# Linear attention with experts and a max MLP: turned keys and receptances multiplied in PSUM, masks over two banks, the selection behind the prefix scan

## What was changed

- **PSUM.** Banks 0 and 1 become one tensor `turn_banks`, banks 2 and 3 one tensor `score_banks`, so that an operation can span two banks.
- **Keys and receptances.** ScalarE's copies to k_t and r_t are gone, and these tiles too. `keys_of` and `receptance_of` read the turned values from two banks at once. ScalarE takes only w; `taken` counts two a pair.
- **Masks.** One predicated copy a half over both heads; `masked` counts two a pair.
- **Order of VectorE.** `keys_of(n+1)` stands between the masks of n. The own-sum of n+2 stands behind `suffix_of(n+2)`. For pair 0 the keys stand ahead of the prefix scan.
- **GpSimd.** The selection for n+1 waits for the prefix scan of n+1; its first product waits for the first prefix scan.
- **Waits of TensorE.** Turn k waits for the copy of w out of the same bank, turn w for the key multiply that reads these banks.
- **to_rows** is filled by ScalarE, right after its first copies of w.

```diff
@@ PSUM
-        bank = [ctx.enter_context(nc.psum_tensor(f"bank{i}", [P, 512], F32)) for i in range(8)]
+        turn_banks = ctx.enter_context(nc.psum_tensor("turn_banks", [P, 2, 512], F32))
+        score_banks = ctx.enter_context(nc.psum_tensor("score_banks", [P, 2, 512], F32))
+        bank = [turn_banks[:, 0], turn_banks[:, 1], score_banks[:, 0], score_banks[:, 1]] + [
+            ctx.enter_context(nc.psum_tensor(f"bank{i}", [P, 512], F32)) for i in range(4, 8)]
@@ GpSimd
+            pool.wait_ge(prefix_ok, 1)
+            own_products(0)
             pool.wait_ge(suffix_ok, 2)
-            own_products(0)
             own_times_u(0)
...
                     own_times_u(n + 2)
+                pool.wait_ge(prefix_ok, n + 2)
                 own_diagonal(n + 1)
@@ ScalarE
-            take(0, "w")
-            take(0, "k")
+            take(0)
+            act.wait_ge(consts, 1)
+            act.wait_ge(rows_clear, 1)
+            for i in range(2):
+                rows = slice(64 * i, 64 * i + D)
+                act.copy(to_rows[rows, :, D * i:D * (i + 1)],
+                         ident[rows, rows].unsqueeze(1).broadcast_to([D, PAIRS, D])).then_inc(emb_ready, 1)
...
             act.wait_ge(zeroed, 4)
-            take(0, "r")
             total_of(0)
-            take(1, "w")
+            take(1)
             for n in range(ALL):
                 key_rows_of(n)
-                if n + 1 < ALL:
-                    take(n + 1, "k")
                 if n + 2 < ALL:
-                    take(n + 2, "w")
+                    take(n + 2)
                 if n:
                     tokens_of(n - 1, 1)
                 if n + 1 < ALL:
-                    take(n + 1, "r")
                     spread_of(n)
@@ VectorE
+            def turned_half(banks):
+                return banks[:, :, 0:HALF * P].rearrange("q x (c t) -> q x c t", c=HALF)
+
             def keys_of(n):
                 dve.wait_ge(suffix_ok, n + 1)
-                dve.wait_ge(taken, k_turns(n))
+                dve.wait_ge(turned, k_turns(n))
...
-                dve.tensor_tensor(key_s[:, n % 2], k_t[:, n % 2], products[:, n % 2, 0, :, 1:P + 1], ALU.mult
+                dve.tensor_tensor(key_s[:, n % 2].rearrange("q (x c) t -> q x c t", x=2), turned_half(turn_banks),
+                                  products[:, n % 2, 0, :, 1:P + 1].rearrange("q (x c) t -> q x c t", x=2), ALU.mult
                                   ).then_inc(key_ok, 1)
...
-                for i in range(2):
-                    dve.copy_predicated(score[:, n % 2, HALF * h:HALF * (h + 1), i],
-                                        later[:, :, :].bitcast(I32),
-                                        bank[2 + i][:, 0:HALF * P].rearrange("q (c t) -> q c t", c=HALF)).then_inc(masked, 1)
+                dve.copy_predicated(score[:, n % 2, HALF * h:HALF * (h + 1)].rearrange("q c i t -> q i c t"),
+                                    later[:, :, :].bitcast(I32).unsqueeze(1).broadcast_to([P, 2, HALF, P]),
+                                    turned_half(score_banks)).then_inc(masked, 1)
@@ TensorE, turn_raw
-                    if name == "r":
-                        if n and x == 0:
-                            pe.wait_ge(masked, 4 * n)
-                    elif s >= 2:
-                        pe.wait_ge(taken, s - 1)
+                    if name == "r" and n:
+                        pe.wait_ge(masked, 2 * n)
+                    if name == "k":
+                        pe.wait_ge(taken, 2 * n + x + 1)
+                    if name == "w" and n:
+                        pe.wait_ge(key_ok, n)
```

More of the change, by code:

```diff
@@ L650, in after, with take @@
                 act.wait_ge(act_seq, seq[0])
-            def take(n, name):
-                if name == "w" and n >= 2:
+            def take(n):
+                if n >= 2:
                     act.wait_ge(prefix_ok, n - 1)
-                if name == "k" and n >= 2:
-                    act.wait_ge(key_ok, n - 1)
-                if name == "r" and n >= 2:
-                    act.wait_ge(rec_ok, n - 1)
                 if n == 0:
@@ L661, in take @@
                 for x in range(2):
-                    act.wait_ge(turned, turn_no(n, name, x) + 1)
-                    src = bank[x + (2 if name == "r" else 0)][:, 0:HALF * P].rearrange("q (c t) -> q c t", c=HALF)
-                    half = slice(HALF * x, HALF * (x + 1))
-                    dst = (k_t if name == "k" else r_t)[:, n % 2, half] if name != "w" else \
-                        decay[:, n % 2, 1:].rearrange("q (c t) -> q c t", c=CH)[:, half, 0:P]
-                    act.copy(dst, src).then_inc(taken, 1)
+                    act.wait_ge(turned, turn_no(n, "w", x) + 1)
+                    act.copy(decay[:, n % 2, 1:].rearrange("q (c t) -> q c t", c=CH)[:, HALF * x:HALF * (x + 1), 0:P],
+                             bank[x][:, 0:HALF * P].rearrange("q (c t) -> q c t", c=HALF)).then_inc(taken, 1)
             def total_of(n):
@@ L722, in _ @@
             act.activation(emb_s[:, 2:3], emb_s[:, 1:2], ACT.Sqrt).then_inc(emb_root, 1)
-            take(0, "w")
-            take(0, "k")
+            take(0)
[5 more added lines that the diff above has]
+                         ident[rows, rows].unsqueeze(1).broadcast_to([D, PAIRS, D])).then_inc(emb_ready, 1)
+            act.wait_ge(emb_turned, 1)
+            for i in range(2):
+                rows = slice(64 * i, 64 * i + D)
+                act.copy(to_rows[rows, :, PW:], bank[7][rows, 0:PAIRS * E].rearrange(
+                    "q (p e) -> q p e", p=PAIRS)).then_inc(emb_ready, 1)
             act.wait_ge(zeroed, 4)
-            take(0, "r")
             total_of(0)
-            take(1, "w")
+            take(1)
             for n in range(ALL):
                 key_rows_of(n)
-                if n + 1 < ALL:
-                    take(n + 1, "k")
                 if n + 2 < ALL:
-                    take(n + 2, "w")
+                    take(n + 2)
                 if n:
@@ L932, in embeddings @@
                 dve.tensor_scalar(emb_in[:, :], emb_in[:, :], emb_s[:, 7:8], None, ALU.mult).then_inc(emb_unit, 1)
[L934 to L945 removed]
             def suffix_of(n):
[L948 removed]
+                dve.wait_ge(taken, 2 * (n + 1))
                 if n >= 2:
```

45 lines of the change are left out of this document (17 added, 28 removed).

## The program it belongs to

```python
for t in range(S):
    kt, vt, rt, wt = (k[:, :, t], v[:, :, t], r[:, :, t], w[:, :, t])
    cur = np.einsum('bhd,bhe->bhde', u[None] * kt, vt)
    y[:, :, t] = np.einsum('bhd,bhde->bhe', rt, state + cur)
    state = wt[:, :, :, None] * state + np.einsum('bhd,bhe->bhde', kt, vt)
...
expert_idx = np.argmax(logits, axis=1)          # logits = xn @ en.T / tau
out[mask] = gate_w[mask, None] * (np.maximum(x[mask] @ w1[e], 0.0) @ w2[e])
...
h = np.maximum(np.maximum(x @ w1, x @ w2), x @ w3)
return (h @ w_out).astype(np.float32)
```

## Baseline

| | us |
|---|---|
| median of 3 runs (lowest, highest) | 758.86 (757.75, 759.08) |
| the profiled execution | 756.63 |
| its span | 754.9 |
| PE busy in the span | 704.2 (93%) |
| DVE busy | 427.8 (57%) |
| ACT busy | 301.8 (40%) |
| POOL busy | 128.7 (17%) |

### One profiled run, no edit

One profiled execution on the slowest core, in us unless ns is written; L12 is line 12 of the kernel. 1 busy time (PEld: TensorE's weight loads), 2 busy tenths in 40 slices (PEclk: granted clock), 3 DMA queues, 4 the chain that ended last, 5 costly groups with the idle time before them and its releaser, 6 DMA issues.

```text
span 754.9 us, 12856 instructions
## 1 busy us (share of the span) xinstructions
PE 704.2 (93%) x4778; PEld 631.0 (84%) x4778; DVE 427.8 (57%) x647; ACT 301.8 (40%) x642; POOL 128.7 (17%) x120
## 2 busy tenths in 40 slices
PE   6798897888589999999999999999999999999995
PEld 6687786777479999999999998898888988989885
DVE  7899999998676666564544545324324333242231
ACT  4466665665365765553443443202112022021110
POOL 4742443341152220000000000020010100201102
PEclk9999999999699999999999999999999999999999
DMA  8966675561177555434334320010000000100001
GB/s 177 198 146 132 133 153 123 122 176 33 31 214 227 175 175 169 144 87 143 106 86 142 105 63 1 0 43 1 11 33 1 32 10 1 43 0 11 32 0 43
DMA packets 148680, 66.44 MB, mean 88 GB/s; under 512 B 119560, under 2 KB 146320, under 8 KB 148624
## 3 DMA queue, kind: packets, MB, share of 16 engines
q1 hardware_dynamic: 131024, 51.13, 26.9%
q0 software_dynamic: 3072, 9.54, 4.0%
q10 hardware_dynamic: 14528, 5.03, 2.5%
HBM read 56.14 MB, written 9.54 MB: 87 GB/s over the span
## 4 chain that ended last, share of the span: by engine, by line
PE 78%; DVE 10%; issue 8%; POOL 1%; DMA 1%; SPq 1%; ACT 0%; DVEq 0%; POOLq 0%
PE bank L1377 23%; PE bank L1379 23%; PE bank L1378 23%; PE bank L1422 3%; PE bank L1477 2%; DVE score L1001 2%; PE bank L1489 1%; DVE bank L1008 1%; DVE products L954 1%; PE bank L1558 1%; DVE rec_s L985 1%; DVE state L1017 1%; PE bank L1409 1%; PE bank L1432 1%; DMA x_got<-x_tokens,slot_tok 1%
## 5 line engine op out<-in xcount | busy, mean ns | idle before, releaser
L1377 PE MATMUL bank<-bh,mh 128*128 128x512 f32 x324 | 127.4, 393 | 0.0
L1379 PE MATMUL bank<-bh,ml 128*128 128x512 f32 x324 | 126.7, 391 | 0.0
L1378 PE MATMUL bank<-bl,mh 128*128 128x512 f32 x324 | 125.7, 388 | 0.0
L635 POOL DMA_INDIRECT out_dram<-o_put,slot_tok x24 | 25.2, 1051 | 438.8 <-DVE o_put L1347 438.8
L1356 DVE TENSOR_TENSOR g<-bank,g 128x512 f32<-128x512 f32 x36 | 24.9, 692 | 122.6 <-ACT g L882 122.6
L1298 DVE SCALAR_TENSOR_TENSOR hl<-bank,hh 128x432 fp32r<-128x432 f32 x64 | 38.8, 607 | 73.2 <-ACT hh L835 71.8
L1379 PEld LDWEIGHTS bank<-bh,ml 128*128 128x128 f32 x324 | 60.6, 187 | 14.3
L882 ACT COPY g<-bank 128x512 f32<-128x512 f32 x36 | 21.1, 587 | 127.0 <-PE bank L1379 127.0
L1378 PEld LDWEIGHTS bank<-bl,mh 128*128 128x128 f32 x324 | 60.8, 188 | 13.1
L1377 PEld LDWEIGHTS bank<-bh,mh 128*128 128x128 f32 x324 | 60.9, 188 | 12.4
L1377 PE MATMUL bank<-xh,w1h 128*128 128x432 f32 x192 | 70.5, 367 | 0.5 <-DVE xl L1258 0.5
(11 more groups left out here) (200 smaller groups left out, 1385.2 us busy)
## 6 DMA issues: line engine op xcount, KB each, us to landing
w_raw<-in_moe_w_dram SPq DMA_DIRECT2D x77, 384.0 KB, 3.3
raw_w<-in_w_dram SPq DMA_DIRECT2D x32, 144.0 KB, 3.4
raw_r<-in_r_dram SPq DMA_DIRECT2D x32, 144.0 KB, 3.0
vals<-in_v_dram SPq DMA_DIRECT2D x32, 144.0 KB, 3.0
x_tokens<-x_rows ACTq DMA_DIRECT2D x32, 144.0 KB, 2.9
raw_k<-in_k_dram SPq DMA_DIRECT2D x30, 144.0 KB, 3.3
w_raw<-in_moe_w_out_dram SPq DMA_DIRECT2D x3, 384.0 KB, 3.2
w_more<-in_moe_w_dram SPq DMA_DIRECT2D x2, 384.0 KB
```

The source lines that it names most:

```text
L635: pool.indirect_dma_start(out=out, out_offset=bass.IndirectOffsetOnAxis(ap=slot_tok[:, n:n + 1], axis=0), in_=o_put[:, n % SB, :], in_offs ...
L1377: pe.matmul(dst, sh, mh_, start=first, stop=False)
L1378: pe.matmul(dst, sh, ml_, start=False, stop=False)
L1379: return pe.matmul(dst, sl_, mh_, start=False, stop=last)
```

## On the chip

Run time went down by 1.7%.

| | before, us | after, us |
|---|---|---|
| median of 4 runs (lowest, highest) | 758.97 (757.75, 759.35) | 745.07 (743.85, 746.83) |
| profiled execution, its span | 756.63, 754.9 | 744.16, 742.4 |

The ratio is 0.9828, with a 95% interval of 0.9812 to 0.9844: 13.9 us faster in the medians, 12.5 in the two profiled executions. The forecast was 745.6.

A forecast was written before the change was run, and what follows sets the result against it. VectorE was taken to set the attention loop's pace, 10.56 us an iteration. The loop's 151.32 becomes 139.65, 11.7 saved, plus 1.5 at the beginning and 0.1 at the end: 13.3 off 758.86 gives 745.6 us, range 739 to 749.

The forecast's parts named there:

- 5: New TensorE waits in the attention loop: 0.3 us for the key multiply before turn w; iteration from 10.56 to 9.6.
- 6: Extra VectorE work of the token logits in the attention loop: 1.75 us for each of three groups.
- 7: Beginning: copies moved to ScalarE and GpSimd's first product starting elsewhere bring the start of pair 1 1.5 us earlier.
- 8: End, after the scores of pair 15: two masks end 0.07 us earlier each on TensorE's chain, 0.1 gained.
- 1: Selection behind the prefix scan: removes 1.00 us of every slowed scan, with some 0.15 to spare before the suffix scan.
- rival A: In the loop the selection meets the suffix scan: about 0.55 us an iteration, 7.7 in all, time 753; chance 0.10.
- 2: Keys and receptances multiplied straight from PSUM in the loop: 0.96 us for 768 elements, no price taken.
- 3: Masks over two banks: two copies of 384 elements become one of 768, about 0.98 us; nothing start to start.
- The bound of 0.80 above: Upper limit on the price of a multiply over two PSUM banks: 0.80 us more, from the scan's two cycles an element.
- D: Rival: two-bank operations in the loop run at half rate, 0.80 us more each, iteration 12.3, time 781; chance 0.06.
- C: Rival: two-bank operations cost 0.1 to 0.2 us each, 0.2 to 0.5 an iteration, time 748 to 752; chance 0.08.
- 4: New order on VectorE in the loop, own-sum and key multiply moved: its work sums to 9.11 us an iteration.

The follow-up runs named there:

- sel_only: The kernel before with one wait added, so that GpSimd's selection waits for the prefix scan, and nothing else; 752.55 us, ratio 0.9915.
- sel_early: The changed kernel with one wait taken out, so that GpSimd's selection no longer waits for the prefix scan; 751.66 us, ratio 0.9918.
- own_between: The changed kernel with the own-sum of n+1 back between the first mask and the key multiply; 744.43 us, ratio 0.9820.
- mask_split: The changed kernel with its masks split again, one predicated copy a head from one bank each; 745.05 us, ratio 0.9807.
- best: The changed kernel with two swaps in TensorE's order and 7 instead of 4 fillers behind each of the four first gathered tiles; 742.38 us, run again 740.84.
- fill: The changed kernel with TensorE's two swaps and 12 fillers behind each of the first three gathered tiles, 7 behind the last; 741.72 us.

## Review

### Why the prediction was right

**The bound** was read rightly: the loop gave 11.68 us where 11.7 were forecast. That agreement is partly luck, see 5 and 6. So is that of the whole: beginning and end missed in opposite ways (7 and 8), and the profiled execution gained 12.5 where 13.3 were forecast; the median still came out at 745.1 because it lay only 0.9 above the profiled execution and not the 2.2 that the forecast took from before.

**1, the selection.** Right: 1.00 us gone from every slowed scan, and the margin to the suffix scan was 0.32 in most plain iterations and 0.15, just what was allowed, in the others; all suffix scans of the loop took 1.76, so rival A never came. sel_only and sel_early show the mechanism from both sides.

**2 and 3, PSUM and two banks.** Right: 0.956 and 0.948 us for the multiplies where 0.96 was taken. Masks 1.02 instead of 0.98, but 0.90 from start to start (91.66 to 92.56) where 0.93 was forecast. The bound of 0.80 above was never near; D and C are out.
The Trainium skill ("VectorE: DVE Perf Modes", the section on the TRN2 errata) would have a PSUM source cost 62 cycles more; the key multiply took 0.95 us from SBUF and 0.96 from two banks of PSUM, so these runs don't show it.

**4, the order.** The own-sum's move was taken as part of VectorE's sum. own_between shows that the sum is not what counts: the same 0.73 us are hidden in a wait in one place and but for 0.18 in the other, and the two kinds of iteration cancel.

**5, the hand-overs.** The chain was the right one: key multiply at 2.38 (2.34 forecast), TensorE's wait of 0.33 (0.3). The iteration is 9.69 instead of 9.59, and the mis-sized term is the hand-over: 0.05 was taken both times, from state to mix_state; turn k's end (90.69) to the key multiply (90.78) is 0.09, and the key multiply's end (91.74) to turn w (91.88) 0.14. Over fourteen iterations 1.4 us too little.

**6, the logits.** Two iterations of a group took 10.27 and 10.43, 1.31 above two plain ones; 1.75 was taken. Three groups: 1.3 us too much. The two errors cancel.

**7, the beginning.** 2.6 us instead of 1.5. The carry scan of pair 0 started at 25.65 instead of 26.70, 1.1 earlier, where 1.5 was taken in all, and TensorE was at its upper clock for mix_state (1.31 us for 20 products, 1.1 less) and the rows behind it (0.4 less), where it had been at the lower one. The forecast had named that possibility as its low end of the range. ScalarE's copies to `to_rows` stand behind its first copies of w, not ahead of them as the prediction had it. Timelines of before and after:

```profile
27.86 2.40 PE L1477 MATMUL bank<-rec_s,state 64*64 64x128 f32 x20 [3.59 <-DVE state L1017]
...
26.77 1.31 PE L1474 MATMUL bank<-rec_s,state 64*64 64x128 f32 x20 [1.94 <-DVE state L1014]
```

mask_split ran these products in 2.40 like the kernel before, best in 1.80. The wait ahead of them was 2.56 to 3.59 us in the seven profiles in which the clock fell between 26.3 and 29.1 us, and 1.26 to 2.20 in the seven others: where it is long it seems to cost twice, as idle time and as clock. It isn't the kernel alone that decides: best waited 2.59 and had its scores of pair 1 at 30.05, the same kernel in best_again waited 1.41 and had them at 28.90. So 1.15 us of the beginning can differ between executions of one kernel. The wait was not varied by itself.

**8, the end.** Forecast as 0.1 gained; 1.8 were lost in the profiled execution, by the clock at the start of the experts. The text held only that the stage would not change. The clock was looked at in the loop alone.

### What to carry to other kernels

When the same operation has two durations in a profile, look at what the neighbour engine does at that moment: here the scan cost 1.77 or 2.77 by whether GpSimd's selection lay on it, and moving one wait was worth 6 us of the loop. Before moving such work, list what VectorE does in the new place and which of it was held in these runs: operations with two inputs in SBUF, and a `tensor_scalar` from SBUF to SBUF. Those with an operand in PSUM were not, so reading one from there makes an operation fit for that place. And once two engines are within a few tenths of each other, a chain of hand-overs decides, not the sum of either: two swaps in TensorE's order gave 0.24 us a plain iteration, when a whole reduction moved on VectorE gave nothing.

### What the runs showed of the hardware that was not expected

- GpSimd's selection holds even a VectorE operation of six elements: 0.76 us instead of 0.15 (sel_early).
- What VectorE loses under the selection was 0.11 to 0.15 us less than the overlap: 1.00 of 1.14, 0.57 of 0.71, 0.57 of 0.72, 0.61 of 0.72 (sel_early). Under one of GpSimd's products the scan at 23.04 lost 0.91 of 1.06.
- One VectorE operation over two PSUM banks has no price that shows: 0.956 us for a multiply of 768 elements (0.95 from SBUF), 1.017 for a predicated copy of 768 (0.578 for 384 from one bank).
- The granted clock fell at the start of the experts in all three profiles of the changed kernel (0.50, from between 199.7 and 200.5 us on) and in none of before, best and fill, behind much the same work (before) or more (best, fill).
